# Three broadcast loads issued by ACT instead of SP, in an attention and feed-forward kernel

## The chip, the cores and the metric

The kernel runs on one core of one Trainium2 chip. The metric is device time in microseconds of one execution; the median of three executions is given. One further execution was recorded by the hardware profiler, and all rows come from it. PE is the matrix engine, DVE the vector engine, ACT the scalar (activation) engine, POOL the GpSimd engine; SP is the engine that only issues DMAs. Each engine works through its own instructions in order, and engines wait for each other on semaphores.

## What is computed

Two batches of 768 tokens, 8 heads of size 64. Attention looks at near keys (distance under 16) one by one, and at all keys in blocks of 32 through one maximum key and one mean value per block. Its output (1536 tokens x 512) goes through two feed-forward layers.

```python
k_sum = k.reshape(B, H, nb, block, D).max(axis=3)      # block = 32
v_sum = v.reshape(B, H, nb, block, D).mean(axis=3)
scores_l = scale * q @ k.T, masked to |i - j| < 16
scores_s = scale * q @ k_sum.T + log(block)
a = softmax(concat(scores_l, scores_s))
x = a @ concat(v, v_sum)                               # (B*S, H*D) = (1536, 512)
x = (silu(x @ w_gate) * (x @ w_val)) @ w_out           # d_ff 1536
h = x @ w_in                                           # d_ff 2048
out = where(h >= 1, h, where(h <= -1, 0, (h + 1) ** 2 / 4)) @ w_out2
```

## The kernel before, in words

**Tiles.** Attention works on 24 tiles of 64 queries, 12 for each batch; LAST_A is 12, and the first batch is tiles s = 0 to 11. A pair of tiles (2 pr, 2 pr + 1) shares one load of queries and one of values. For a tile, PE makes scores of 128 columns for each head: 96 for the window of near keys (WIN = 96) and 32 for the block keys. So the value tile v_s has 128 partitions for each of the 12 tiles: partitions 0 to 95 hold rows of v, loaded by load_v, and partitions 96 to 127 hold the block means v_sum, which are the same for all 12 tiles. place_first_sums(j) writes these: one DMA that broadcasts v_sum[96:] into tiles 0 to 3 (j = 0), 4 to 7 (j = 1) or 8 to 11 (j = 2) (SUMS_AT). It reads SBUF and writes SBUF.

**One tile of the first batch.** PE: first_scores(s) (L574). DVE: mask_scores(s) (L1190). ACT: exponentials(s), four activations with their accumulators (L896). DVE: inverses(s) (L1202, L1204). POOL: normalise(s) (L1474). PE: first_transposes(s) (L595). ACT or DVE: copy_trans(s) (L909 or L1197; DVE for s = 1, 3, 5, 7). PE: values(s) (L615), first in the loop step s = 7. DVE or ACT: first_copy_out. Masked scores have two buffers, probabilities four. The loops of the engines are written by hand: in step s, PE makes scores s and transposes s - 3, ACT copies transposes s - 3 and makes exponentials s, DVE masks s and inverts s - 1.

**Block means.** PE adds up v_tok_a in value_sums(0) (L551), after step 3. DVE copies the result into v_sum in place_v_sum (L1178), in its step s = 3 behind the mask of tile 3, and raises v_sum_ready to 1. The sum loads wait for this. values(0), values(4) and values(8) wait for the sum load of their group (v_first_sums[j]), besides v_first_loaded[pr] at each even tile. Later, copy_late_sums on ACT waits for all three before v_sum is overwritten for the second batch.

**SP's queue.** SP issues all DMAs, in one written order. For the first batch: the first keys (k_raw), queries (q_a, q_b, q_d), the first unit's weights (w_raw 0, two halves), v_tok_a, v pairs 0 and 1; then the three sum loads, of which the first waits for v_sum_ready; then v pair 2, q pair 5, v pair 3, load_w(1) (two halves of w_raw 1), v pairs 4 and 5. Then SP waits for v pair 4 to land (v_first_loaded[4]) and issues the second batch's keys k_raw_b (L390) and values v_tok_b (L397), waits for the scores of tile 11, and goes on with load_w(2) and the loads of the second batch. load_v of the first batch, load_q and load_w(0 to 2) have no wait of their own.

**POOL's order.** Besides normalise(s), POOL prepares the weights of units 0 and 1: for unit 0 first_weight_sums in steps 1 to 3, first_w_lo_a, first_w_lo_b in steps 4 and 5, and first_w_lo_s in step 7 (L1516, which needs ACT's copy w_hi_s(0), L952, made after exponentials 7); for unit 1 first_weight_sums(1, 0) in step 8 (L1494, L1495), behind a wait for both halves of w_raw 1, then steps 9 and 10. All of these stand in line with the normalise calls.

**After it.** PE goes on with the products of the feed-forward layers (L625, L737, L771) in four phases, with the second batch's attention threaded into the first of them.

Of the kernel before, what the change touches and what calls it, by code (L numbers as in the profile page):

```python
# [13 lines left out]
P = 128  # L14
# [4 lines left out]
DM = H * D  # L19
# [8 lines left out]
WIN = QT + 2 * WINDOW  # L28
# [50 lines left out]
SUMS_AT = ((0, 4), (4, 8), (8, TILES))  # L79
# [41 lines left out]
def build(nc, q_t, k_t, v_rows, w1, w2, out):  # L121
    ctx = ExitStack()
    with ctx:
        def at(name, offset, shape, dt=F32):
            return nc.alloc_sbuf_tensor_at(name, [P] + shape, dt, offset=BASE + offset)

        def sem(name):
            return ctx.enter_context(nc.semaphore(name))
# [20 lines left out]
        v_s = at("v_s", 128000, [TILES, DM])  # L149
# [15 lines left out]
        v_sum = at("v_sum", 193536, [DM])  # L165
# [33 lines left out]
        def first_trans_ps(s):  # L199
            return quads(AT1 if s == LAST_A - 2 else X1)  # L200
# [46 lines left out]
        def prob_of(s):  # L247
            return prob_s[:, s % RING] if s < LAST_A else prob[:, s % 2]
# [17 lines left out]
        v_sum_ready = sem("v_sum_ready")  # L266
# [3 lines left out]
        v_first_sums = [sem(f"v_first_sums{j}") for j in range(len(SUMS_AT))]  # L270
# [111 lines left out]
        def _(sp):  # L382
# [18 lines left out]
                sp.dma_start(q[:, c0:c0 + 2].rearrange("p s a i -> p (s a i)"),  # L401
                             q_t[0, :, 2 * pr * PAIRS * QT:(2 * pr + 2) * PAIRS * QT]).then_inc(q_loaded[pr], 16)

            def place_first_sums(j):
                if j == 0:
                    sp.wait_ge(v_sum_ready, 1)
                c0, c1 = SUMS_AT[j]
                sp.dma_start(v_s[WIN:, c0:c1], v_sum[WIN:].unsqueeze(1).to_broadcast([P - WIN, c1 - c0, DM])  # L408
                             ).then_inc(v_first_sums[j], 16)

            def place_late_sums():
                sp.wait_ge(v_sum_ready, 2)
                sp.wait_ge(trans_done, LAST_A)
                sp.dma_start(v_a[WIN:], v_sum[WIN:].unsqueeze(1).to_broadcast([P - WIN, 4, DM])).then_inc(v_late_sums, 16)
# [22 lines left out]
            def load_v(pr):  # L437
                b, t0 = divmod(2 * pr, TILES)
                v, c0 = v_slots(pr)
                if pr == FIRST:  # L440
                    sp.wait_ge(trans_done, LAST_A)
                elif pr >= FIRST + 2:
                    sp.wait_ge(attn_done, 2 * pr - 2)
                rows = v_rows[b, t0 * QT:t0 * QT + WIN, :]
                both = bass.AP(rows.tensor, rows.offset, [rows.ap[0], (QT * DM, 2), (1, DM)])
                loaded = v_first_loaded[pr] if pr < FIRST else v_late_loaded[pr % 2]
                sp.dma_start(v[0:WIN, c0:c0 + 2], both).then_inc(loaded, 16)
# [33 lines left out]
            load_v(0)  # L481
            load_q(4)
            load_v(1)
            place_first_sums(0)
            place_first_sums(1)
            place_first_sums(2)
            load_v(2)
            load_q(5)
            load_v(3)
# [48 lines left out]
        def _(pe):  # L538
# [59 lines left out]
            def values(s, dst):  # L598
                v, c0 = v_slots(s // 2)
                r = c0 + s % 2  # L600
                if s % 2 == 0:
                    pr = s // 2
                    pe.wait_ge(v_first_loaded[pr] if pr < FIRST else v_late_loaded[pr % 2], v_count(pr))
                    for j, (c0, _) in enumerate(SUMS_AT):
                        if s == c0:
                            pe.wait_ge(v_first_sums[j], 16)
                    if pr == FIRST:
                        pe.wait_ge(v_late_sums, 16)
                pe.wait_ge(*copied(s))
                for x in range(2):  # L610
                    for half, row in ((0, 0), (1, 1), (1, 0), (0, 1)):
                        i = 2 * row + x
                        a = pair_at(i, half)
                        c = (2 * a + row) * D
                        last = nc.tensor.matmul(dst[row * D:row * D + D, a], v[:, r, c:c + D],  # L615
                                                prob_t_of(s)[:, i, half * QT:half * QT + QT], start=True, stop=True)
                last.then_inc(attn_done, 1)
# [253 lines left out]
        def _(act):  # L871
            def copy_late_sums():
# [5 lines left out]
                                                v_sum_ps[1][BLOCK * j:BLOCK * j + BLOCK, 0:QUARTER], ACT.Copy)  # L878
                last.then_inc(v_sum_ready, 1)

            def first_copy_out(pr):
                act.wait_ge(attn_done, 2 * pr + 2)
                dst = raw[0][:, :, 2 * pr * QT:(2 * pr + 2) * QT].rearrange("p a (t c) -> p t a c", t=2)
                nc.scalar.activation(dst, bank[(V0, V1)[pr % 2]].rearrange("p (t a c) -> p t a c", t=2, a=PAIRS), ACT.Copy
                                     ).then_inc(last_out, 1)

            def exponentials(s):
                act.wait_ge(masked_ready, s + 1)
                if s < LAST_A:
                    if s >= RING:  # L890
                        act.wait_ge(trans_done, s - RING + 1)
                elif s >= LAST_A + 2:
                    act.wait_ge(trans_done, s - 1)
                c = s % RING
                for a in range(PAIRS):
                    last = nc.scalar.activation(prob_of(s)[:, a], masked[:, s % 2, a], ACT.Exp, scale=-1.0,  # L896
                                                bias=neg_max[:, c, a:a + 1], accum_out=total[:, c, a, 0:1])
                last.then_inc(exp_done, 1)

            def copy_trans(s, src):  # L900
                act.wait_ge(trans_done, s + 1)
                if s < LAST_A:
                    if s == 5:
                        act.wait_ge(v_sum_done, 1)
                    if s >= SLOTS_T:
                        act.wait_ge(attn_done, s - SLOTS_T + 1)
                elif s >= LAST_A + 2:
                    act.wait_ge(attn_done, s - 1)
                nc.scalar.activation(prob_t_of(s), src, ACT.Copy).then_inc(prob_t_ready, 1)  # L909
# [38 lines left out]
            def w_hi_s(u):  # L948
                act.wait_ge(s_ready, u + 1)
                if u >= 2:  # L950
                    act.wait_ge(p3_done, u - 1)
                nc.scalar.activation(w_hi[:, u % 2, W_S2:W_S4 + 1], w_sum[:], ACT.Copy).then_inc(ws_hi, 1)  # L952
# [101 lines left out]
            for s in range(LAST_A):  # L1054
                if s >= 3 and s - 3 not in TRANS_DVE:
                    copy_trans(s - 3, first_trans_ps(s - 3))
                exponentials(s)
                if s == 7:
                    w_hi_s(0)
            copy_trans(LAST_A - 3, first_trans_ps(LAST_A - 3))  # L1060
            x_part_hi(0, X_B11)
            copy_trans(LAST_A - 2, first_trans_ps(LAST_A - 2))
            first_copy_out(3)
            x_part_hi(0, X_B21)
            copy_trans(LAST_A - 1, first_trans_ps(LAST_A - 1))
            first_copy_out(4)
            w_hi_a(1)
            first_copy_out(5)
            x_part_hi(0, X_B22)
            p1_copy(0)  # L1070
# [502 lines left out]
```

## Time and profile before

| what | us |
|---|---|
| median of 3 runs | 597.59 |
| lowest and highest | 596.39, 601.51 |
| the profiled execution, its own time | 598.34 |
| its span in the profile | 596.5 |
| PE busy | 578.1 (97%) |
| DVE, ACT, POOL busy | 456.4, 362.4, 83.7 |
| the DMA queue's share of 16 engines | 30.6% |

The span is what the profile covers from first to last instruction; about 1.8 us of the execution's time lie around it. All times of rows are us from the start of the span. Busy times leave out instructions that only issue DMAs or wait. The landing of a DMA is counted from its issue to the semaphore that tells that all its data is there. The DMA share is the mean busy share of 16 DMA engines and can read a little over 1.

### The profile page before, as it was taken

The page shows a single profiled execution, that of the slowest core. Times are in us where ns is not written, and L with a number is a line of the kernel's source. Part 1 is how long each engine was busy: PE and PEld are TensorE (multiplying, and loading weights), DVE is VectorE, ACT ScalarE, POOL GpSimd, SP SyncE. Part 2 cuts the span into 40 slices and gives each one's busy share as a digit, 9 for nine tenths or more (in the row PEclk, how much of TensorE's full clock was granted, in tenths as well). Part 3 has the DMA queues.
Part 4 walks back from the last instruction along what each step waited for, and adds up shares of the span by engine and source line. Part 5 has one row for each costly group of instructions (what it writes and reads, how often), then busy time and mean ns, then how long its engine had stood idle before and what let it go on. Part 6 is the DMA issues. An engine that isn't in the chain of part 4 may idle for free.

```text
span 596.5 us, 10717 instructions
## 1 busy us (share of the span) xinstructions
PE 578.1 (97%) x3984; PEld 541.0 (91%) x3984; DVE 456.4 (77%) x908; ACT 362.4 (61%) x733; POOL 83.7 (14%) x80
## 2 busy tenths in 40 slices
PE   3989999999999999999999999999999999999997
PEld 3767899999999999999999999998888999988886
DVE  6769788777585668888686668998998679979833
ACT  4886988889745465555545456665664456655532
POOL 3760331333300002222200000000000000000000
PEclk9989999999999999999999999999999999999999
DMA  9897543262121112223222111421211423012112
GB/s 329 201 293 237 157 126 117 88 196 70 39 71 54 35 36 75 73 78 130 71 71 57 51 36 71 124 88 50 68 60 36 146 67 124 1 48 73 57 54 106
DMA packets 31523, 57.64 MB, mean 97 GB/s; under 512 B 3184, under 2 KB 5744, under 8 KB 31472
## 3 DMA queue, kind: packets, MB, share of 16 engines
q1 hardware_dynamic: 31472, 56.96, 30.6%
q8 instruction: 32, 0.52, 0.4%
q14 instruction: 19, 0.16, 0.1%
HBM read 52.23 MB, written 3.15 MB: 93 GB/s over the span
## 4 chain that ended last, share of the span: by engine, by line
PE 91%; DMA 2%; ACT 2%; SPq 1%; DVE 1%; POOL 1%; issue 1%; DVEq 0%; ACTq 0%; POOLq 0%
PE ps L625 48%; PE ps L771 22%; PE ps L737 17%; PE ps L615 2%; PE ps L595 1%; DMA w_raw<-w_dram 1%; DMA k_raw<-k_t_dram 1%; PE ps L588 1%; PE ps L551 1%; POOL prob_s L1474 1%; ACT prob L896 1%; SPq L408 0%; SPq L401 0%; PE ps L745 0%; DVE masked L1190 0%
## 5 line engine op out<-in xcount | busy, mean ns | idle before, releaser
L625 PE MATMUL ps<-x_hi,w_hi 128*128 128x384 f32 x560 | 190.3, 340 | 1.6 <-DVE x_lo L1241 1.0
L625 PE MATMUL ps<-x_lo,w_hi 128*128 128x384 f32 x560 | 187.5, 335 | 0.0
L625 PE MATMUL ps<-x_hi,w_lo 128*128 128x384 f32 x560 | 187.3, 335 | 0.0
L625 PEld LDWEIGHTS ps<-x_hi,w_hi 128*128 128x128 f32 x560 | 105.1, 188 | 5.7 <-issue 2.5
L625 PEld LDWEIGHTS ps<-x_hi,w_lo 128*128 128x128 f32 x560 | 105.2, 188 | 0.1
L625 PEld LDWEIGHTS ps<-x_lo,w_hi 128*128 128x128 f32 x560 | 105.1, 188 | 0.0
L1016 ACT ACTIVATE wout_hi<-wout_raw 128x512 fp32r<-128x512 f32 x56 | 35.3, 631 | 92.4 <-PE ps L771 50.2
L771 PE MATMUL ps<-wout_hi,hid_lo 128*128 128x512 f32 x192 | 74.8, 389 | 0.0
L771 PE MATMUL ps<-wout_lo,hid_hi 128*128 128x512 f32 x192 | 74.8, 389 | 0.0
L771 PE MATMUL ps<-wout_hi,hid_hi 128*128 128x512 f32 x192 | 74.7, 389 | 0.0
L1302 DVE TENSOR_TENSOR wout_lo<-wout_raw,wout_hi 128x512 fp32r<-128x512 f32 x56 | 39.3, 702 | 40.4 <-ACT wout_hi L1016 40.2
L737 PE MATMUL ps<-hid_hi,wout_hi 128*128 128x384 f32 x192 | 64.4, 335 | 0.0
L737 PE MATMUL ps<-hid_hi,wout_lo 128*128 128x384 f32 x192 | 64.2, 334 | 0.0
L1265 DVE TENSOR_TENSOR w_lo<-w_sum,w_hi 128x1024 fp32r<-128x1024 f32 x39 | 47.6, 1221 | 21.6 <-ACT w_hi L952 21.6
L1484 POOL TENSOR_TENSOR h<-part,silu 128x384 f32<-128x384 f32 x36 | 44.5, 1244 | 123.5 <-ACT silu L1008 94.3
L737 PE MATMUL ps<-hid_lo,wout_hi 128*128 128x384 f32 x182 | 60.9, 335 | 0.0
L1308 DVE TENSOR_TENSOR hid_lo<-h,hid_hi 128x768 fp32r<-128x768 f32 x56 | 54.6, 976 | 1.5
L1029 ACT ACTIVATE hid_hi<-h 128x768 fp32r<-128x768 f32 x56 | 46.6, 833 | 2.4 <-DVE h L1317 2.4
L952 ACT ACTIVATE w_hi<-w_sum 128x1024 fp32r<-128x1024 f32 x40 | 42.1, 1052 | 4.3 <-PE ps L625 4.3
L771 PEld LDWEIGHTS ps<-wout_hi,hid_lo 128*128 128x128 f32 x192 | 36.0, 188 | 7.5
L771 PEld LDWEIGHTS ps<-wout_hi,hid_hi 128*128 128x128 f32 x192 | 36.1, 188 | 7.4
L771 PEld LDWEIGHTS ps<-wout_lo,hid_hi 128*128 128x128 f32 x192 | 36.0, 188 | 7.3
(124 smaller groups left out, 905.2 us busy)
## 6 DMA issues: line engine op xcount, KB each, us to landing
w_raw<-w_dram SPq DMA_DIRECT2D x80, 256.0 KB, 3.0
wout_raw<-w_dram SPq DMA_DIRECT2D x56, 256.0 KB, 2.6
out_dram<-y_out SPq DMA_DIRECT2D x12, 256.0 KB, 2.1
v_s<-v_rows_dram SPq DMA_DIRECT2D x6, 384.0 KB, 9.0
v_a<-v_rows_dram SPq DMA_DIRECT2D x6, 384.0 KB, 3.7
v_tok_a<-v_rows_dram SPq DMA_DIRECT2D x3, 512.0 KB, 8.0
k_raw_b<-k_t_dram SPq DMA_DIRECT2D x3, 512.0 KB, 4.8
v_tok_b<-v_rows_dram SPq DMA_DIRECT2D x3, 512.0 KB, 7.3
```

What stands on the lines that cost most here:

```text
L551: last = nc.tensor.matmul(v_sum_ps[b][BLOCK * j:BLOCK * j + BLOCK, 0:QUARTER], sel[:, c0:c0 + BLOCK], (v_tok_a, v_tok_b)[b][:, i, j * QUAR ...
L615: last = nc.tensor.matmul(dst[row * D:row * D + D, a], v[:, r, c:c + D], prob_t_of(s)[:, i, half * QT:half * QT + QT], start=True, stop=True)
L625: last = nc.tensor.matmul(dst, lhs, rhs, start=start and kk == 0 and i == 0, stop=kk == 1 and i == 2, skip_group_check=not start)
L737: last = nc.tensor.matmul(bank[ACC1[j]][:, 0:T], lhs, rhs, start=i == 0 and e == 0, stop=ends and e == 2)
L771: last = nc.tensor.matmul(bank[ACC2[j]][:], lhs, rhs, start=i == 0 and e == 0, stop=ends and e == 2)
L952: nc.scalar.activation(w_hi[:, u % 2, W_S2:W_S4 + 1], w_sum[:], ACT.Copy).then_inc(ws_hi, 1)
L1016: nc.scalar.activation(wout_hi[:, n % 2], wout_raw[:, n % RAWS], ACT.Copy).then_inc(wout_hi_ready, 1)
L1029: nc.scalar.activation(hid_hi[:, n % 2], h[:, c], ACT.Copy).then_inc(hid_hi_ready, 1)
L1265: nc.vector.tensor_tensor(w_lo[:, u % 2, W_S2:W_S4 + 1], w_sum[:], w_hi[:, u % 2, W_S2:W_S4 + 1], ALU.subtract).then_inc(ws_lo, 1)
L1302: nc.vector.tensor_tensor(wout_lo[:, n % 2], wout_raw[:, n % RAWS], wout_hi[:, n % 2], ALU.subtract).then_inc(wout_lo_ready, 1)
L1308: nc.vector.tensor_tensor(hid_lo[:, n % 2], h[:, c], hid_hi[:, n % 2], ALU.subtract).then_inc(hid_lo_ready, 1)
L1484: nc.gpsimd.tensor_tensor(dst, part[:, u % 2, c], silu[:, c], ALU.mult).then_inc(h_pool, 1)
```

## The change

The function place_first_sums moves from SP to ACT. ACT calls it for j = 0, 1, 2 in its loop steps s = 3, 4, 5, each time behind exponentials(s). The wait on v_sum_ready, ahead of the first one, moves with it. SP's queue then runs from the first key load to v pair 5 with no wait in it. Sizes, sources, destinations and semaphores of the three loads stay as they are.

```diff
-            def place_first_sums(j):
-                if j == 0:
-                    sp.wait_ge(v_sum_ready, 1)
-                c0, c1 = SUMS_AT[j]
-                sp.dma_start(v_s[WIN:, c0:c1], v_sum[WIN:].unsqueeze(1).to_broadcast([P - WIN, c1 - c0, DM])
-                             ).then_inc(v_first_sums[j], 16)
...
             load_v(0)
             load_q(4)
             load_v(1)
-            place_first_sums(0)
-            place_first_sums(1)
-            place_first_sums(2)
             load_v(2)
             load_q(5)
             load_v(3)
...
+            def place_first_sums(j):
+                if j == 0:
+                    act.wait_ge(v_sum_ready, 1)
+                c0, c1 = SUMS_AT[j]
+                nc.scalar.dma_start(v_s[WIN:, c0:c1], v_sum[WIN:].unsqueeze(1).to_broadcast([P - WIN, c1 - c0, DM])
+                             ).then_inc(v_first_sums[j], 16)
...
                 exponentials(s)
+                if 3 <= s < 3 + len(SUMS_AT):
+                    place_first_sums(s - 3)
                 if s == 7:
                     w_hi_s(0)
```

## Rows read from the trace of the kernel before

**Rows 1.** Busy time by stretch; columns: stretch, length, busy of five engines, PEclk, DMA, GB/s

```profile
18.00:21.00 3.00, 2.08 (x73) 1.75 (x69) 2.76 (x14) 0.64 (x3) 0.78 (x2) 1.00 0.33 79
26.00:34.00 8.00, 6.74 (x184) 5.59 (x174) 5.51 (x32) 6.45 (x29) 6.27 (x6) 1.00 1.04 261
39.00:40.00 1.00, 1.00 (x15) 0.67 (x15) 1.00 (x1) 0.90 (x3) 0.88 (x1) 0.50 1.05 426
45.00:597.00 552.00, 546.66 (x3303) 514.39 (x3301) 425.75 (x753) 331.68 (x618) 58.54 (x48) 1.00 0.26 82
```

**Rows 2.** The chain that ended last, in order of time: start, length, what

```profile
11.01 1.66 ACT prob_s L896 x8
...
13.22 1.05 POOL prob_s L1474
...
19.39 0.76 SPq L408
...
20.19 1.18 SPq L408
...
21.41 0.60 SPq L408
...
25.71 8.31 DMA w_raw<-w_dram
```

**Rows 3.** Waits from 0 to 100 us: total, times, longest

```profile
SPq L408 <- DVE v_sum L1178: 10.3, 1, 10.3
...
POOL w_sum L1494 <- DMA w_raw<-w_dram: 1.1, 1, 1.1
...
DVE k_sum L1171 <- DMA k_raw_b<-k_t_dram: 0.3, 1, 0.3
```

**Rows 4.** POOL in order of time: start, length, line, tiles, idle before

```profile
28.70 1.04 POOL L1474 TENSOR_TENSOR prob_s<-prob_s,inv 128x512 f32<-128x512 f32 x1 [0.77 <-DVE inv L1204]
29.69 2.35 POOL L1516 TENSOR_TENSOR w_lo<-w_sum,w_hi 128x1024 fp32r<-128x1024 f32 x1
32.00 1.04 POOL L1474 TENSOR_TENSOR prob_s<-prob_s,inv 128x512 f32<-128x512 f32 x1
34.10 0.73 POOL L1494 TENSOR_TENSOR w_sum<-w_raw 128x256 f32<-128x256 f32 x1 [1.06 <-DMA w_raw<-w_dram]
...
35.47 1.04 POOL L1474 TENSOR_TENSOR prob_s<-prob_s,inv 128x512 f32<-128x512 f32 x1
```

**Rows 5.** PE in order of time

```profile
23.82 0.69 PE L615 MATMUL ps<-prob_ts,v_s 128*64 128x64 f32 x16
...
30.78 0.22 PE L615 MATMUL ps<-prob_ts,v_s 128*64 128x64 f32 x1 [1.26 <-issue]
...
36.95 0.60 PE L595 MATMUL ps<-ident,prob_s 128*128 128x128 f32 x4 [0.96 <-ACT prob_tx L909]
38.34 1.09 PE L595 MATMUL ps<-ident,prob_s 128*128 128x128 f32 x4 [0.80 <-POOL prob_s L1474]
```

**Rows 6.** DVE and SP in order of time, near 34 and 35 us

```profile
34.31 0.18 DVE L1204 RECIPROCAL inv<-denom 128x4 f32<-128x4 f32 x1
...
35.02 1.30 SPq L390 DMA_DIRECT2D k_raw_b<-k_t_dram  x3
```

**Rows 7.** ACT in order of time

```profile
20.36 0.40 ACT L896 ACTIVATE prob_s<-masked,neg_max 128x128 f32<-128x128 f32 x1 [2.60 <-DVE neg_max L1190]
...
27.49 1.05 ACT L952 ACTIVATE w_hi<-w_sum 128x1024 fp32r<-128x1024 f32 x1
...
31.62 0.60 ACT L909 ACTIVATE prob_tx<-ps 128x512 f32<-128x512 f32 x1 [1.55 <-PE ps L595]
```

**Rows 8.** DMAs issued at 8.52, 19.39 and 21.41: size, us from issue to landing

```profile
v_s<-v_rows_dram SPq DMA_DIRECT2D x1, 384.0 KB, 12.3
...
v_s<-v_sum SPq DMA_DIRECT2D x1, 256.0 KB, 3.3
...
v_s<-v_sum SPq DMA_DIRECT2D x1, 256.0 KB, 4.7
```

## The prediction, made before the changed kernel was run

> **What bounds the kernel now.** I read four views: busy time by stretch, the chain of work that ended last, the waits, and then the order of time of each engine around the three loads that move.
>
> From 45 us to the end PE is busy 546.7 of 552 us, and the 16 DMA engines have a mean share of 0.26 [rows 1]. Nothing that moves in the first batch can shorten that part; it can only start it sooner or later. So the whole question is how early the first batch hands over to the feed-forward products, near 43 us.
>
> In the first batch no engine bounds alone. The chain runs through the value sums on DVE, then through SP's queue (the three sum loads at 19.39, 20.19 and 21.41, taking 0.76, 1.18 and 0.60 us), then through the landing of w_raw, 8.31 us [rows 2]. The stop in SP's queue before the first sum load is 10.3 us, waiting for v_sum [rows 3]. At the far end of this chain POOL waits 1.06 us for w_raw: normalise(8) starts at 32.00 and takes 1.04, so it is over at 33.04, and the weight sums of step 1 start at 34.10 [rows 3, 4]. POOL works in order, so normalise(9) starts only at 35.47 [rows 4], and later PE stands 0.80 us at a transpose until POOL's normalise(10) is done, at 38.34 [rows 5]. That one wait of 1.06 us is what the change can take away.
>
> **The change part by part.** Removed: SP's stop of 10.3 us and three issues. Added: the same three issues on ACT, the first with the wait on v_sum_ready, after exponentials 3, 4 and 5. Moved forward: seven loads that stand behind the stop (v pair 2, q pair 5, v pair 3, two halves of w_raw 1, v pairs 4 and 5), and behind these SP's wait for v pair 4, after which come k_raw_b (35.02) [rows 6] and v_tok_b.
>
> *Loads.* The issue moves by up to 13 us (from behind the third sum, 21.41 + 0.60, to just behind v pair 1 at about 9), the landing by far less, because the DMA engines are the limit there. From 18 to 21 us their share is 0.33, from 26 to 34 it is 1.04 [rows 1]. The empty room is 3 x (1 - 0.33) = 2.0 us, and the bytes are the same, so everything behind it can come 2.0 us sooner and no more. The half of w_raw that the chain shows would land at 25.71 + 8.31 = 34.0, less 2.0 = 32.0. That is before POOL asks at 33.04: the wait of 1.06 us goes. k_raw_b's gate moves from 35.02 to about 33.0 [rows 6]; DVE's wait for it, 0.3 us [rows 3], goes too, in parallel, so I don't add it.
>
> *The first issue on ACT* costs nothing: v_sum is ready at 19.39 and ACT is idle for 2.60 us before 20.36, when exponentials 4 start [rows 7]; 19.39 + 0.76 = 20.15. ACT's wait on v_sum_ready lies in the same idle time. If that cover were gone, it would cost 0.76 us at most, queued ahead of exponentials 4.
>
> *The second and third issues* fall in a full stretch: from 20.36 to about 30.1 ACT never stops; exponentials 7 are over at 27.49, when the copy into w_hi starts [rows 7]. No row shows a DMA issued by ACT. Bounds: below, nothing, if ACT's issue part works while activations queued before it are still running; a gain is excluded, since nothing leaves ACT. Above, the dearest of the same three loads on SP, 1.18 us each [rows 2]. I take the middle one of the three, 0.76 us, so 2 x 0.76 = 1.5 us, as it is the same transfer.
>
> This delay runs on: exponentials 7 end at 27.49 + 1.5 = 29.0. From the end of exponentials to the start of their normalise took 13.22 - (11.01 + 1.66) = 0.55 us at tile 0 [rows 2]. So normalise(7) starts at 29.55, not 28.70: 0.85 later [rows 4]. The w_lo work of 2.35 us and normalise(8) follow directly [rows 4], so normalise(8) is over at 33.04 + 0.85 = 33.9. By then w_raw has landed (32.0), and the weight sums start at 33.9 instead of 34.10. Gain on POOL: 1.06 - 0.85 = 0.2 us, carried by normalise(9) and (10) to the transpose at 38.34. ACT has idle time of 1.55 us before 31.62 [rows 7], set by PE, so the 1.5 us is just swallowed there and goes no further on ACT.
>
> *The sums themselves.* Three sum loads landed at 19.39 + 3.3 = 22.7 and 21.41 + 4.7 = 26.1 (first and third), so one takes about 3.4 / 2 = 1.7 us of the DMA engines [rows 8]. In the changed kernel the engines are full at 19.4 with SP's loads. If the two queues share evenly, a sum needs 1.7 us more: 5.0 us, landing at 24.4. values(0) starts at 23.82 [rows 5] and would stand 0.6 us. Then a transpose comes 0.6 us late, whose copy on ACT is 1.5 us late anyway: hidden. The second and third have more than 1 us to spare.
>
> The Trainium skill bears on this ("DMA: Bandwidth & Descriptors", "Queues, rings and completion order"): SP and ACT own one ring each on the same 16 engines, and an engine goes round the rings packet by packet. By that rule the sum is the one above; if all loads stood in one line it would be the third rival below. The same page says ("Issuing engines are not separate DMA queues") that issuing from more engines saves only issue time; the trace agrees in so far as the share of 1.04 leaves no more bandwidth to win. No run here shows yet how two issuing engines share.
>
> *Sum.* The profiled execution took 598.3 us (span 596.5 and 1.8 around it). 598.34 + 0.85 (POOL later) - 1.06 (wait gone) = 598.13, a change of -0.2 us. Its own time is 0.75 above the median of the runs shown, 597.59, so against that median the forecast is 597.4.
>
> **The rivals.**
>
> *ACT's issues are free.* Then the whole wait is gained. normalise(9) also needs the inverses of tile 9, made by DVE at 34.31 + 0.18 = 34.5 [rows 6], which allow it about 0.9 us sooner than 35.47; and PE's transposes before it end at 36.95 + 0.60 = 37.55 [rows 5], so the transpose moves from 38.34 to 37.55: -0.8. Further, PE's granted clock is 0.50 at 39 to 40 us (1.2 instead of 2.4 GHz) after PE stood still [rows 1]; four transposes took 0.60 us before and 1.09 there [rows 5]. With less standing still, three such steps may run at full clock: 3 x 0.49 = 1.5. Together up to -2.3, middle -1.5: 596.1. For it: activations without waits between them are queued densely. Against it: SP's own issues stand back to back, one at a time.
>
> *ACT's issues are dear, or the loads collide.* At 1.18 each the delay is 2.36, normalise(7) comes 1.7 late, normalise(8) ends at 34.7, and 34.7 - 34.1 = +0.6; ACT's idle time is overrun by 0.8. A sum that lands 1 us later than by even shares stands on PE and adds some 0.5 to 1. PE also has a gap of 1.26 us before 30.78 with no releaser, in the stretch where the DMA share is over 1 [rows 1, 5]; a second such gap is possible now that the engines are full from 19 us on. Middle +1.5: 599.1. The turning point is 0.9 us for one issue: above it, ACT's delay eats the wait's 1.06 us and the slack of 0.7 before normalise(7).
>
> *Slower by a single mechanism: the sums stand behind SP's loads.* SP's loads landed in the order of their issue, with up to 12.3 us to landing [rows 8]. If ACT's transfer stood at the end of the same line, it would come after v pair 5. v pair 4 landed just ahead of 35.02 [rows 6] and v pair 5 about 1 us behind it, 36.0 (an estimate); less 2.0 (idle room) and 3 x 1.7 (sums no longer ahead) it is 28.9, and sum 0 lands at 30.6, against 23.82 needed: PE stands 6.8 us at values(0). Less the 1.5 us of ACT's idle time and some cover, +5: 602.6. It decides once sum 0 lands after about 25.4.
>
> *It doesn't do what it says.* SP can be stopped by full queues when it issues seven more loads at once; then loads land as before and only ACT's cost is left: +0.5, 598.1.
>
> **How the numbers follow.** Chances: forecast (within 0.7 us of -0.2) 0.50; issues free 0.22; dear or colliding 0.20; behind SP's loads 0.05; no effect 0.03. The range takes the free bound, 597.6 - 2.3 - 0.1, as its low end, 595.2, and at its high end passes the dear case by 1.5 for a clock that falls at another place, 600.6; it leaves out the case behind SP's loads and the runs' own outliers (the three of before reach 601.5). A measurement of this kernel can tell about 1%, 6 us, from no change. No case but the third reaches near it: faster 0.01, same 0.95, slower 0.04.
>
> **What would show it.** In the changed kernel's trace: SP's seven loads issued by about 13 us; DMA share near 1 through 18 to 21 us; the half of w_raw landing near 32 and no POOL wait for it; normalise(7) later by about 0.85; ACT with two gaps of about 0.76 after exponentials 4 and 5, none of note after 3; sum 0 landing near 24.4 and values(0) within 0.6 us of 23.8; k_raw_b issued near 33. The prediction is wrong in its size if ACT's gaps are under 0.2 or over 0.9, and in kind if PE stands several us at values(0), or if the time from 45 us on changes in length.

## The result and the profile after

| | before | changed |
|---|---|---|
| median | 597.47 us (4 runs) | 603.83 us (4 runs) |
| lowest, highest | 596.39, 601.51 | 602.60, 605.21 |
| ratio, 95% interval | | 1.0092, 1.0061 to 1.0122 |
| profiled execution, its span | 598.34, 596.5 | 605.21, 603.0 |
| the loads behind the first batch's v pair 1, as SP issues them | from 22.06 us | from 9.3 us |
| PE starts values(0) | 23.82 | 29.41 |
| PE starts the feed-forward products | 43.11 | 49.62 |

The changed kernel is 0.9% slower: 6.4 us by the medians, 6.5 us by the two spans. From the first feed-forward product to the end nothing moved: 596.5 - 43.11 = 553.4 us before, 603.0 - 49.62 = 553.4 us after. The loss lies in the first 50 us, and in one place above all. Lines above 400 moved up: what was L615 (values) is L605, L595 (transposes) is L585, L574 (first scores) is L564; L875 is the DMA issue that ACT now has.

PE in order of time in the changed kernel (start, length, line, tiles, idle before and what ended it), to be read against [rows 5]:

```profile
24.08 0.27 PE L564 MATMUL ps<-k_sum,q_b 64*64 64x32 f32 x8
29.41 1.12 PE L605 MATMUL ps<-prob_ts,v_s 128*64 128x64 f32 x16 [5.07 <-issue]
30.47 1.12 PE L585 MATMUL ps<-ident,prob_s 128*128 128x128 f32 x4
...
33.79 0.93 PE L605 MATMUL ps<-prob_ts,v_s 128*64 128x64 f32 x16
...
37.16 0.66 PE L585 MATMUL ps<-ident,prob_s 128*128 128x128 f32 x4
...
43.56 0.60 PE L585 MATMUL ps<-ident,prob_s 128*128 128x128 f32 x4 [1.34 <-POOL prob_s L1473]
```

The second row is values(0). PE has ended the scores of tile 7 at 24.35 and then stands 5.07 us. The profile names no releaser, but values(0) waits for v pair 0 (landed near 19), a copied transpose (there since 16.5) and sum 0. Issues of the sums on ACT, with size and us to landing, one stretch each:

```profile
v_s<-v_sum ACTq DMA_DIRECT2D x1, 256.0 KB, 9.5
...
v_s<-v_sum ACTq DMA_DIRECT2D x1, 256.0 KB, 10.5
...
v_s<-v_sum ACTq DMA_DIRECT2D x1, 256.0 KB, 10.3
```

Sum 0 is issued at 19.78 and lands at 19.78 + 9.5 = 29.3; PE starts at 29.41. Before, it landed 3.3 us after its issue [rows 8]. ACT itself loses nothing. ACT in order of time:

```profile
19.78 0.71 ACTq L875 DMA_DIRECT2D v_s<-v_sum  x1
20.75 0.40 ACT L893 ACTIVATE prob_s<-masked,neg_max 128x128 f32<-128x128 f32 x1 [2.72 <-PE ps L585]
20.82 0.59 ACTq L875 DMA_DIRECT2D v_s<-v_sum  x1
21.15 0.39 ACT L893 ACTIVATE prob_s<-masked,neg_max 128x128 f32<-128x128 f32 x1
...
22.70 0.59 ACTq L875 DMA_DIRECT2D v_s<-v_sum  x1
22.79 0.39 ACT L893 ACTIVATE prob_s<-masked,neg_max 128x128 f32<-128x128 f32 x1
23.17 0.39 ACT L893 ACTIVATE prob_s<-masked,neg_max 128x128 f32<-128x128 f32 x1
```

The second and third issues (0.59 us each) run beside activations that follow each other every 0.38 us. What the sum loads wait for is seen in the DMA queues. q1 is SP's, q10 ACT's; columns are packets, MB and the share of the 16 engines, in stretches of 2 us from 20 to 28 us:

```profile
q1 hardware_dynamic: 251, 0.46, 103.9%
...
q1 hardware_dynamic: 259, 0.49, 108.1%
...
q1 hardware_dynamic: 244, 0.44, 94.8%
q10 hardware_dynamic: 17, 0.03, 6.0%
...
q1 hardware_dynamic: 131, 0.25, 55.2%
q10 hardware_dynamic: 128, 0.24, 52.1%
```

From 20 to 24 us, with sum 0 issued at 19.78, no packet of ACT's queue moves; the first ones move between 25 and 26 us. From then on the two queues share evenly. So the load first waits about 6 us, while SP's queue moves some 1.4 MB (0.46 + 0.49 + 0.44), and then needs some 3.5 us at half the engines. About 2 us of the 6 are there in the runs below with nothing in front, too, so the line itself costs about 4.

While PE stands, its clock falls. Busy time by stretch; the last columns are PEclk, DMA share and GB/s (against [rows 1]):

```profile
18.00:21.00 3.00, 3.00 (x67) 2.22 (x60) 2.30 (x13) 0.28 (x2) 1.05 (x2) 1.00 1.08 240
...
28.00:29.00 1.00, 0.00 (x0) 0.00 (x0) 0.00 (x0) 0.00 (x0) 0.46 (x1) 0.50 1.07 266
```

The granted clock is at 0.50 (1.2 GHz) from about 27.5 to past 34 us, after PE had been idle from 24.35. values(0), a transpose and values(1) take 1.12 us each instead of 0.66 to 0.69.

**Where the 6.5 us come from**, by PE's starts in both traces. Arrival at values(0), 24.34 for 23.82: +0.52 (the first scores start 0.28 later already). Standing: +5.07. From values(0) to values(2), at the low clock: 33.79 - 29.41 = 4.38 for 26.34 - 23.82 = 2.52: +1.86. From values(2) to the transpose after values(4): 37.16 - 33.79 = 3.37 for 30.93 - 26.34 = 4.59: -1.22, because the gap of 1.26 us in values(4) [rows 5] is gone. The rest to 49.62: +0.28. Sum +6.51.

### The profile page after: what moved, and what is told of

Read it like the earlier page. It is cut to its first block, busy times and chain, and to the rows that moved or that the text cites. A ratio compares the mean times of both kernels' runs of the same rounds, so it can differ in the third digit from the quotient of the medians.

```text
span 603.0 us, 10717 instructions
## 1 busy us (share of the span) xinstructions
PE 581.1 (96%) x3984; PEld 543.5 (90%) x3984; DVE 457.3 (76%) x908; ACT 362.7 (60%) x733; POOL 83.7 (14%) x80
## 4 chain that ended last, share of the span: by engine, by line
PE 92%; ACT 2%; issue 2%; POOL 1%; DMA 1%; DVE 1%; SPq 0%; ACTq 0%; DVEq 0%; POOLq 0%
PE ps L615 47%; PE ps L761 22%; PE ps L727 16%; PE ps L605 2%; PE ps L585 2%; DMA k_raw<-k_t_dram 1%; PE ps L578 1%; PE ps L541 1%; POOL prob_s L1473 1%; PE ps L564 1%; ACT prob_s L893 1%; ACT prob L893 1%; POOL w_lo L1515 0%; PE ps L735 0%; DVE masked L1189 0%
## 5 line engine op out<-in xcount | busy, mean ns | idle before, releaser
L615 PE MATMUL ps<-x_hi,w_hi 128*128 128x384 f32 x560 | 190.3, 340 | 1.6 <-DVE x_lo L1240 1.0
L615 PE MATMUL ps<-x_lo,w_hi 128*128 128x384 f32 x560 | 187.5, 335 | 0.0
L615 PE MATMUL ps<-x_hi,w_lo 128*128 128x384 f32 x560 | 187.3, 335 | 0.0
L615 PEld LDWEIGHTS ps<-x_hi,w_hi 128*128 128x128 f32 x560 | 105.1, 188 | 5.7 <-issue 2.5
L615 PEld LDWEIGHTS ps<-x_hi,w_lo 128*128 128x128 f32 x560 | 105.2, 188 | 0.1
L615 PEld LDWEIGHTS ps<-x_lo,w_hi 128*128 128x128 f32 x560 | 105.1, 188 | 0.0
```

The source lines that it names most:

```text
L615: last = nc.tensor.matmul(dst, lhs, rhs, start=start and kk == 0 and i == 0, stop=kk == 1 and i == 2, skip_group_check=not start)
```

## The experiments

Theory A: a DMA that another engine issues has to let pass a line of SP's loads that is already in front of it, and only then shares with them. Theory B: ACT's queue is slow in itself. Theory C: ACT's own time for the issues is what costs. A further theory, D, came out of the first four runs. Apart from time, four figures are followed: the landing of sum 0, PE's stop at values(0), the gap inside values(4), and the start of the first feed-forward product, after which every run needs 553.4 to 553.8 us. Single runs carry the spread of this kernel: kernels before on the same chips read 596.7 to 601.4 us.

### SP waits again, ACT issues

```diff
             load_v(1)
+            sp.wait_ge(v_sum_ready, 1)      # on top of the changed kernel
             load_v(2)
```

> ACT issues the three sum loads, as in the changed kernel, but SP again waits for v_sum_ready between v pair 1 and v pair 2. Theory A (a load issued by ACT has to let pass what SP has queued before it): at 19.8 us nothing of SP's is left in front, sum 0 lands within 3 to 5 us of its issue, PE does not stand at values(0) for more than 0.5 us, POOL's wait for w_raw of about 1 us is back, and the time is that of the kernel before, 597 to 598.5. Theory B (ACT's own queue is slow in itself, at its first use or for this broadcast): sum 0 still lands 9 to 10 us after its issue and the time stays at 603 to 604. Theory C (it is ACT's own time for the issues that costs): gaps of 0.6 us behind exponentials 4 and 5 show on ACT and the time is 598.5 to 600.

Measured: 601.70 us median against 598.63, ratio 1.0056 (1.0033 to 1.0079). Sum 0 lands 6.1 us after its issue, neither 3 to 5 nor 9 to 10, and its first packet moves 2.3 us after the issue instead of about 6. PE in order of time:

```profile
25.36 0.69 PE L606 MATMUL ps<-prob_ts,v_s 128*64 128x64 f32 x16 [1.73 <-issue]
...
33.39 0.22 PE L606 MATMUL ps<-prob_ts,v_s 128*64 128x64 f32 x1 [2.34 <-issue]
```

The stop at values(0) falls from 5.07 to 1.73 us: theory B is out, theory A holds with a correction, as SP issues v pair 2, q pair 5 and v pair 3 at 19.1 to 20.5, in the same moment as ACT's sums. ACT shows no gaps behind its issues, so theory C is out too. But the time is not that of the kernel before: theory A's 597 to 598.5 us and its stop of 0.5 us at most were both missed, and POOL has no wait for w_raw, as PE's delay reaches it first. The second row is the last product of values(4), the same one that has a gap of 1.26 us before [rows 5]; here the gap is 2.34. That was unexpected and became theory D.

### SP issues the sums, last

```diff
-            place_first_sums(0..2)          # on SP, between v pair 1 and v pair 2
...
             load_v(5)
+            place_first_sums(0..2)          # on SP
```

> No DMA from ACT: SP issues all its first-batch loads up to v pair 5 and the three sums behind them. On one queue nothing can pass. Theory A, strict form (ACT's transfer stands at the end of one common line): the same as the changed kernel, sum 0 lands 9 to 10 us after its issue, near 29.3 us, 603 to 605 in all. Theory A, mild form (only a part of SP's loads goes first, then the two share evenly): here sum 0 lands only after v pair 5, at about 29 to 31 us, and PE stands at values(0) 1 to 2 us longer than in the changed kernel, 604 to 607.

Measured: 608.08 us (one run). Sum 0, issued at 18.91, lands 13.7 us later, at 32.6; PE stands 9.25 us at values(0). This is later than expected (29 to 31, and 604 to 607 in all) and 3.3 us later than in the changed kernel. So on one queue the sums stand behind everything, while ACT's queue passes a part of SP's loads: the mild form of theory A. The strict form, one common line, would have given equal landings.

### Less in front: 1024 KB, and 384 KB

```diff
             load_v(2)
+            sp.wait_ge(v_sum_ready, 1)      # second kernel: here
             load_q(5)
             load_v(3)
+            sp.wait_ge(v_sum_ready, 1)      # first kernel: here
             load_w(1)
```

> As the changed kernel, but SP holds w_raw 1 and v pairs 4 and 5 back until v_sum_ready; v pairs 2 and 3 and q pair 5 (1024 KB) go ahead. Theory A: what is in front of sum 0 shrinks from about 2.3 MB to about 1 MB, its first packet moves at about 24 us instead of 25.7, it lands 6 to 8 us after its issue, PE stands 2 to 4 us at values(0), 600 to 602 in all. Theory B: lands 9 to 10 us after its issue, as in the changed kernel, 603 to 605.

> ACT issues the sums; SP issues only v pair 2 (384 KB) ahead and holds the rest until v_sum_ready. Theory A: sum 0 lands between the 6.1 us with nothing ahead and the 9.7 us with 1024 KB ahead, at 7 to 8.5 us after its issue; PE stands 2.5 to 4 us at values(0); 600.5 to 604. If only the loads that SP issues at the same moment count, and not those in front, it lands at 6.1 us as with nothing ahead.

Measured: with 1024 KB in front 605.37 us, sum 0 lands 9.7 us after its issue at 19.17, PE stands 5.32 us. With 384 KB in front 601.88 us, 6.4 us after its issue at 19.10, PE stands 1.95 us, and the gap in values(4) is 2.23 us. Each is one run. The first missed all of theory A's figures (6 to 8 us, a stop of 2 to 4, 600 to 602 in all), and its landing and stop are those of the changed kernel: 1024 KB in front cost as much as 2304 KB. Its first packets moved earlier, though: ACT's queue shows them between 23 and 24 us there, between 20 and 21 with 384 KB in front, between 25 and 26 in the changed kernel; they then share with w_raw 1, issued at the same moment, and need 5.3 us from there to the landing. Why so much longer than the 3.7 of the changed kernel, these runs don't show. The second missed theory A's 7 to 8.5 us and its stop of 2.5 to 4; its landing is nearer to the other forecast, 6.1 as with nothing in front. So the dose is seen in the first packet, and hardly in the landing.

### More in front: k_raw_b and v_tok_b too

```diff
-            sp.wait_ge(v_first_loaded[4], 16)
             for c in range(3):
                 load_k_raw(1, c)
```

> The changed kernel without SP's wait for v pair 4: the second batch's keys and values (3 MB more) are queued before sum 0 too. Theory A strict (everything that SP has queued before moves first): sum 0 lands only after all of it, 18 us or more after its issue, and the time is over 610. Theory A capped (what goes first is a line of fixed length, about the 1.3 MB that went ahead of ACT's first packet in the changed kernel): first packet at about 25.7 us, sum 0 lands 9 to 11 us after its issue, 602 to 606.

Measured: 603.12 us (one run); sum 0, issued at 17.17, lands 9.6 us later, its first packets move between 22 and 23 us, and PE stands 5.24 us. The strict form (18 us, over 610) is refuted: what goes first is limited. The dose was smaller than planned, as SP was only in the middle of issuing k_raw_b at 17.17 and reached v_tok_b at 20.18; but k_raw_b did not go ahead of the sum. In this execution v_sum was ready 2.6 us sooner than in the changed kernel: the first scores began 0.9 us sooner, and PE ran the value sums in 1.52 us instead of 2.79. The granted clock reads 1.00 in both, so it does not explain this. The gap in values(4) is back, 1.17 us, though PE had stood before it. SP's issues show where the rest of the line stands. SP in order of time:

```profile
13.26 2.37 SPq L440 DMA_DIRECT2D v_s<-v_rows_dram  x2
15.67 4.46 SPq L390 DMA_DIRECT2D k_raw_b<-k_t_dram  x3
20.18 6.76 SPq L397 DMA_DIRECT2D v_tok_b<-v_rows_dram  x3
```

Three issues of k_raw_b took 1.30 us in the kernel before [rows 6]; here 4.46, and v_tok_b 6.76. So SP is held back when much is queued already.

### POOL issues the sums

```diff
+                if s == 3:                  # POOL, ahead of normalise(3); ACT's three calls taken out
+                    pool.wait_ge(v_sum_ready, 1)
+                    nc.gpsimd.dma_start(...)   # three times, same tiles and semaphores
                 normalise(s)
```

> SP's queue as in the changed kernel (2.3 MB in front), but POOL issues the three sum loads, at about 19.5 us, ahead of normalise(3). If the line stands in what SP and ACT share for issuing, POOL's transfer passes it: its first packet moves within 2 us of its issue, sum 0 lands 4 to 6 us after it, and PE stands under 2 us at values(0). If the line stands in the DMA engines, POOL's first packet moves 5 to 6 us after its issue as ACT's did, sum 0 lands 9 us or more after it, and the time is 603 to 607. POOL's own time for the three issues, 1 to 3 us, delays normalise(3) in either case.

Measured: 603.17 us (one run). Sum 0, issued at 20.26, lands 8.6 us later, between the two forecasts (4 to 6, 9 or more); PE stands 4.37 us. The three issues take POOL 1.81 us. DMA queues (q0 is POOL's), stretches of 2 us from 22 to 28 us:

```profile
q1 hardware_dynamic: 274, 0.51, 106.2%
...
q1 hardware_dynamic: 255, 0.47, 96.8%
q0 software_dynamic: 9, 0.04, 8.6%
...
q0 software_dynamic: 90, 0.31, 62.8%
q1 hardware_dynamic: 97, 0.18, 39.7%
```

POOL's first packets move between 25 and 26 us, about 5 us after the issue, as ACT's did. A queue of another kind doesn't pass the line either, so it isn't something that only SP and ACT share. How much SP's queue moves between the issue of sum 0 and its first packet says more than the time does (the first packet read to 0.2 us):

| sum 0 issued by | in front of it | first packet after | SP's queue moves meanwhile |
|---|---|---|---|
| ACT, changed kernel | 2304 KB | 5.8 us | 1.36 MB |
| ACT, k_raw_b in front too | more | 5.4 us | 1.40 MB |
| POOL | 2304 KB | 5.3 us | 1.36 MB |
| ACT | 1024 KB | 4.4 us | 1.05 MB |
| ACT | 384 KB | 1.7 us | 0.36 MB |
| ACT, SP waits for v_sum_ready | nothing | 2.3 us | 0.30 MB |

1024 KB are 1.05 MB: there all that stood in front went first. With more in front it is 1.4 MB each time, though in the changed kernel another 0.8 MB of SP's loads were still to come. So the line holds about 1.4 MB. That it stands at the DMA engines, behind the point where the queues come together, is inferred from this; where inside them, these runs don't show. How fast POOL's queue starts with nothing in front was not run; the equal 1.36 MB speaks against a delay of its own.

### w_raw 1 ahead of the sums

```diff
             load_v(1)
+            load_w(1)                       # on top of the kernel before
             place_first_sums(0)
...
             load_v(3)
-            load_w(1)
```

> The kernel before with one edit: SP issues w_raw 1 (512 KB) ahead of the three sums instead of behind v pair 3. Theory A: the engines carry it in the 2.0 us of room between 18 and 21 us, sum 0 is late by 1 us at most and lands near 23.5, POOL's wait of 1.06 us for w_raw is gone, and the time is 0.5 to 2 us below the kernel before, 595.5 to 597. If the room is not there (512 KB at 250 to 400 GB/s are 1.3 to 2 us ahead of the sums), PE stands up to 1 us at values(0) and the time is 597 to 598.5.

Measured: 598.03 us median against 598.63, ratio 1.0005 (0.9977 to 1.0032), 12 runs from 596.2 to 604.4: theory A's gain is not there, the time is the one forecast for the case that the room is missing. The profiled execution took 603.04 and is one of the long ones, so its gap is not that of the median. In it POOL's wait for w_raw is gone, as wanted; sum 0 lands 5.6 us after its issue, at 24.8 and not near 23.5, PE stands 1.16 us at values(0); and then:

```profile
29.90 0.68 PE L615 MATMUL ps<-prob_ts,v_s 128*64 128x64 f32 x15
34.21 0.27 PE L615 MATMUL ps<-prob_ts,v_s 128*64 128x64 f32 x1 [3.62 <-issue]
```

Again the last product of values(4), now with 3.62 us. Such a product has no wait of its own. What is special about it is its place in PE's instruction list. Instructions come by DMA too: the trace has a queue q8 of the kind instruction. That it is PE's is inferred from the times that follow. In the stretches of 1 us in which PE's gap is preceded by a packet of q8, one packet of 0.02 MB moves at 27 to 28 us in the kernel before (gap over at 30.78), at 30 to 31 with SP waiting (33.39), and here at 31 to 32 (34.21). Each time PE goes on about 3 us later. That is theory D: PE's next instructions stand behind SP's loads, as ACT's transfer did. In the changed kernel the gap would be missing because PE stood anyway and its instructions (q8 packet at 31 to 32) were there when it reached values(4) at 36.55.

The packet of q8 before that one supports this best, because PE has not yet stood anywhere for the sums. It moves at 19 to 20 us in the kernel before and at 24 to 25 us in the changed kernel, though PE ends its value sums at 18.0 and 18.4 us:

```profile
q8 instruction: 1, 0.02, 7.4%
...
q8 instruction: 1, 0.02, 8.4%
```

Wherever SP is stopped with nothing queued ahead, it moves at 19 to 20 us, with 384 or 512 KB queued ahead at 20 to 21, and with 1024 KB or more at 23 to 25 (21 to 22 in the run with k_raw_b in front, in which all of this came up to 2.6 us sooner).

### A shorter line when PE's instructions come

```diff
             load_q(5)
+            sp.wait_ge(scores_done, 9)      # on top of the kernel before; second kernel: behind load_w(1)
             load_v(3)
             load_w(1)
             load_v(4)
             load_v(5)
```

> The kernel before with one added wait: SP issues v pair 3, w_raw 1 and v pairs 4 and 5 only after the scores of tile 8 (about 26.3 us instead of 24.7 to 27.1). Theory D (PE's gap before the last product of values(4) is an instruction fetch that stands behind SP's queued loads): the line is shorter when the fetch comes, the gap of 1.26 us shrinks to 0.5 us or less, and the time is 0.3 to 1.5 us below the kernel before. Rival: the gap has nothing to do with the line (it sits at that instruction whatever is queued): 1.2 us or more remain, the time is that of the kernel before or up to 1 us more, as w_raw may land 1 us later.

> The kernel before with the wait for the scores of tile 8 put behind w_raw 1, so that only v pairs 4 and 5 (768 KB) are held to about 26.3 us (they were issued at 26.19 to 27.1 anyway). Theory D (PE's gap is a fetch behind the line of queued loads): v pair 3 and w_raw 1 still stand in the line at 24 to 26 us, so most of the gap stays, 0.8 to 1.6 us, and the time is that of the kernel before. If it was v pairs 4 and 5 that stood in front of the fetch, or if the mere wait on SP helped, the gap is gone as with the longer hold.

Measured, the long hold: 597.46 us median against 599.30, ratio 0.9975 (0.9962 to 0.9988); 12 runs lie within 597.0 to 598.0, where those of the kernel before on the same chip spread from 597.4 to 600.6. PE in order of time, values(3), then values(4) in one piece:

```profile
27.40 0.69 PE L616 MATMUL ps<-prob_ts,v_s 128*64 128x64 f32 x16
...
28.71 0.69 PE L616 MATMUL ps<-prob_ts,v_s 128*64 128x64 f32 x16
29.32 0.66 PE L596 MATMUL ps<-ident,prob_s 128*128 128x128 f32 x4
...
36.57 0.60 PE L596 MATMUL ps<-ident,prob_s 128*128 128x128 f32 x4 [2.18 <-POOL prob_s L1475]
37.45 0.63 PE L596 MATMUL ps<-ident,prob_s 128*128 128x128 f32 x4 [0.29 <-POOL prob_s L1475]
38.01 0.69 PE L616 MATMUL ps<-prob_tx,v_s 128*64 128x64 f32 x16
```

The gap is gone, and PE's clock is not lowered at 37 to 40 us, where the same transpose took 1.09 us before [rows 5]. The first feed-forward product starts at 41.39 instead of 43.11. POOL's wait for w_raw is 0.30 us: issued 1.4 to 2 us later, w_raw 1 still lands about a microsecond sooner. The rival (the gap sits there whatever is queued) is out.

But the 1.72 us gained here are not the gap's. PE only stands elsewhere for it, 2.18 us at a transpose: first for POOL, whose normalise(9) is over at 35.63, then for nothing that the trace names, until 2.5 us after a further packet of q8. It starts there at 36.57, where the kernel before started at 36.95. At the next transpose, for which both wait for POOL, the lead is 0.89 us (37.45 for 38.34). It is POOL's own: 0.12 us that it was ahead at normalise(8), and 0.76 us from the shorter wait for w_raw. The other 0.83 us are gained behind that transpose, where the clock stayed up. From 39 to 40 us, against 0.50 in [rows 1]:

```profile
39.00:40.00 1.00, 0.85 (x14) 0.72 (x16) 1.00 (x2) 1.00 (x3) 0.00 (x0) 1.00 0.96 340
```

Whether a missing gap keeps the clock up is not shown: in the short hold, with a gap, it stays at 1.00, and in the last experiment, without one, it falls to 0.50. Nor is it known what makes an execution of the kernel before long or short; on this chip 7 of its 17 runs lie at 597.3 to 598.2 and 10 at 599.2 to 600.6, and with the long hold all 12 lie in the range of the short ones. So the hold's gain is measured, and its cause stays open between w_raw's sooner landing, the clock and the gap.

The short hold: 597.34 us (one run), gap 0.73 us, a little under the 0.8 to 1.6 expected; v pairs 4 and 5 are issued at 26.83 instead of 26.19. The time was forecast to be that of the kernel before (598.82 on this chip, from 597.1 to 601.4), and one run can't tell. Nor is the gap of a single execution known to this accuracy, so it says only that the gap stays where v pair 3 and w_raw 1 still stand in the line.

### ACT issues, with a short line

```diff
+            sp.wait_ge(v_sum_ready, 1)      # on top of the changed kernel
             load_v(2)
             load_q(5)
+            sp.wait_ge(scores_done, 9)
             load_v(3)
```

> ACT issues the sums as in the changed kernel, but SP waits for v_sum_ready before v pair 2 and for the scores of tile 8 before v pair 3, so that its line is short both when the sums are issued and when PE's instructions are fetched. Theories A and D together: sum 0 lands 4.5 to 6 us after its issue (only v pair 2 and q pair 5 share with it), PE stands 0.3 to 1.5 us at values(0), the gap in values(4) is 0.3 us or less, and the time is 0.996 to 1.000 of the kernel before. If ACT's issuing has a cost of its own beside the line, the time stays above the kernel before, as 1.0056 did with the line only partly shortened.

Measured: 599.24 us median against 598.82, ratio 1.0005 (0.9985 to 1.0024). Sum 0 lands 5.1 us after its issue, PE stands 0.69 us at values(0), the gap in values(4) is gone. The time lies just outside the expected 0.996 to 1.000, with an interval that reaches into it. With the line short at both moments the loss of 0.9% has gone, though ACT still issues the sums. Against the hold alone on SP there is still nothing gained: on SP the sums go out ahead of v pair 2, here beside it. Whether ACT's queue would reach SP's 3.3 us with nothing beside it, no run shows.

## Why the prediction was wrong, point by point

- **What bounds the kernel.** Right: the part from the first feed-forward product on did not move, and everything was decided before it. Incomplete: I had named the gap of 1.26 us in values(4) as something that could come a second time, and not asked what it was.
- **SP's loads come 2.0 us sooner.** Right in kind: SP issued the last two of the seven from 13.65 us on, the share from 18 to 21 us went from 0.33 to 1.08, and k_raw_b's issue moved from 35.02 to 32.20 (33.0 forecast). The second half of w_raw 1 landed near 29, not 32.0, since the sums no longer went ahead of it; POOL never waited for it. The 1.06 us were thus won, and not worth anything: POOL's normalise(7) came at 36.40 with PE's delay.
- **ACT's two issues cost 1.5 us.** Wrong, and it would have made the forecast better: they cost nothing, as the first rival had it. An issue of 0.59 us ran beside queued activations.
- **The step that failed: "If the two queues share evenly, a sum needs 1.7 us more: 5.0 us, landing at 24.4."** Measured 9.5 us, landing at 29.3. The sharing is even, at 55% and 52% of the engines, as the Trainium skill has it ("DMA: Bandwidth & Descriptors", "Queues, rings and completion order"). What was missed is that it starts only about 6 us after the issue, when the line of SP's loads in front (about 1.4 MB) has moved. So PE stood 5.07 us at values(0), where the sum had 0.6 us, hidden. I treated the queues as rings to choose from at any moment. One row could have made me doubt it: v pair 1 took 12.3 us to land [rows 8], so much was queued at the moment of an issue; how a second queue fares against that, no row of before showed.
- **The rival of the slower side** ("the sums stand behind SP's loads") was the nearest: 602.6 forecast by it against 603.83, sum 0 at 30.6 against 29.3, PE's stop 6.8 against 5.07. Its form was too strict; the run with the sums last on SP is what it describes, and gave 608. I gave it 0.05, which was the misjudgement: nothing in the trace of before showed a second queue passing the first, and the rule on the choice between rings stood in for that evidence.
- **A term that was missing: PE's clock.** I had counted 1.5 us of slack on ACT against such a stop. The low clock after the stop cost 1.9 us instead, and the gap in values(4) gave 1.2 back. That the rival's total came out near is partly luck: these terms cancel in part.
- **The range** ended at 600.6 and left this case out, with 0.95 on "within 1%". The measured ratio, 1.0092, lies inside that bound, but its interval reaches over it; the direction was wrong.

## What to carry to other kernels

Handing a small, urgent DMA to another engine does not let it pass what SP has already issued: here about 6 us went by before its first packet (about 2 with nothing in front), and a further 3.5 us at half the bandwidth. A stop in the loading engine's queue can be worth having: it keeps the line short for the transfer that is due next. Before taking such a stop away, look at the DMA share where it stands and at what is due just behind it; issue early only what is due early, and hold the rest, which here gave 0.9975 of the kernel before (0.9962 to 0.9988) with one added wait.

## What the runs showed of the hardware

- A second queue's transfer waits for a line of the first queue's loads that is limited in length. With 2304 KB of SP's loads ahead of it, and with k_raw_b and v_tok_b being issued on top, sum 0 landed after 9.5 and 9.6 us. By the queues' rows 1.36 and 1.40 MB of SP's moved first, and 1.36 MB ahead of a transfer that POOL issued, which landed after 8.6 us.
- PE's instruction fetch comes later when more loads are queued. A packet of q8 moved at 19 to 20 us with SP stopped and at 23 to 25 us with 1024 KB or more in front. The gap at one product of values(4) was 0 to 3.62 us depending on what SP had queued, and PE went on 2.5 to 3.1 us after the packet in the six executions that have the gap. That the fetch stands in the same line as the transfers of ACT and POOL fits all runs, but the moment at which it is requested is not in the trace, so this part is inferred. That the gap costs the kernel before any time is not shown.
- A DMA issue on ACT (0.59 to 0.71 us in the changed kernel's trace) took no time from activations already queued.
